# A clustered-attention mixer: packed one-hot transposes, a reordered attention loop, and a redistributed angle stage

**Profile.** How to read it: one execution, slowest core, us unless ns; L and a number is a source line. 1 busy time by engine, 2 the same in 40 slices (tenths; PEclk the granted TensorE clock), 3 DMA queues, 4 the chain that set the end, 5 groups by cost and what they waited for, 6 DMA issues and landing times.

```text
span 710.7 us, 11568 instructions
## 1 busy us (share of the span) xinstructions
PE 679.5 (96%) x4154; PEld 642.3 (90%) x4154; DVE 418.0 (59%) x697; ACT 331.6 (47%) x641; POOL 226.4 (32%) x164
## 2 busy tenths in 40 slices
PE   3899999999999998999999999999997999999998
PEld 3788898989898887889999999999996999999998
DVE  7498979888898988345202303412389834783133
ACT  3687878787978788524401201302345504421010
POOL 5549352534535374302500000100175502461000
PEclk9999999999999999999999999999999899999999
DMA  6364735435353451101300000100411100000022
GB/s 211 70 155 125 182 78 139 112 88 133 66 133 66 99 145 44 45 1 46 104 0 1 1 1 0 44 0 1 125 53 47 59 0 1 1 1 1 0 84 95
DMA packets 16016, 45.44 MB, mean 64 GB/s; under 512 B 2544, under 2 KB 4592, under 8 KB 15984
## 3 DMA queue, kind: packets, MB, share of 16 engines
q1 hardware_dynamic: 15984, 45.00, 23.4%
HBM read 24.15 MB, written 3.15 MB: 38 GB/s over the span
## 4 chain that ended last, share of the span: by engine, by line
PE 83%; DVE 11%; issue 3%; ACT 2%; DMA 0%; DVEq 0%; ACTq 0%
PE ps L457 17%; PE ps L458 17%; PE ps L459 17%; PE ps L494 7%; PE ps L502 5%; PE ps L486 4%; PE ps L503 4%; PE ps L487 4%; PE ps L467 3%; PE ps L478 2%; DVE pt_lo L1056 2%; PE ps L509 1%; DVE turn L1165 1%; DVE neg_max L1028 1%; DVE z_s L1170 1%
## 5 line engine op out<-in xcount | busy, mean ns | idle before, releaser
L1028 DVE TENSOR_REDUCE neg_max<-ps 128x1 f32<-128x768 f32 x96 | 91.5, 953 | 25.7 <-PE ps L487 22.8
L1056 DVE TENSOR_TENSOR pt_lo<-ps,pt_hi 128x384 fp32r<-128x384 f32 x192 | 97.4, 548 | 11.5 <-ACT pt_hi L758 11.1
L758 ACT ACTIVATE pt_hi<-ps 128x384 fp32r<-128x384 f32 x192 | 84.5, 489 | 38.0 <-PE ps L494 36.6
L783 ACT ACTIVATE prob<-ps,neg_max 128x768 f32<-128x768 f32 x96 | 86.8, 905 | 13.9 <-DVE neg_max L1028 12.6
L867 ACT ACTIVATE g_s<-ps 128x384 fp32r<-128x384 f32 x48 | 23.6, 492 | 139.4 <-PE ps L459 139.4
L459 PE MATMUL ps<-u_s,ch_s 128*128 128x384 f32 (+1 forms) x256 | 85.5, 334 | 0.0
L457 PE MATMUL ps<-u_s,ch_s 128*128 128x384 f32 (+1 forms) x256 | 85.5, 334 | 0.0
L458 PE MATMUL ps<-u_s,ch_s 128*128 128x384 f32 (+1 forms) x256 | 85.5, 334 | 0.0
L494 PE MATMUL ps<-ident,prob 128*128 128x128 f32 x576 | 83.1, 278 | 1.4 <-DVE pt_lo L1056 1.3
L494 PEld LDWEIGHTS ps<-ident,prob 128*128 128x128 f32 x576 | 66.8, 143 | 11.2 <-DVE pt_lo L1056 3.2
L502 PE MATMUL ps<-pt_lo,v_s 128*128 128x384 f32 x192 | 70.1, 365 | 4.8 <-DVE o_sum L1035 4.8
(11 more groups left out here) (142 smaller groups left out, 1516.1 us busy)
## 6 DMA issues: line engine op xcount, KB each, us to landing
stage<-ch_dram SPq DMA_DIRECT2D x9, 768.0 KB, 4.4
qa<-pair_s SPq DMA_DIRECT2D x30, 192.0 KB, 3.0
ka<-pair_s SPq DMA_DIRECT2D x30, 192.0 KB, 3.8
raw<-q_dram SPq DMA_DIRECT2D x8, 384.0 KB, 4.2
raw<-k_dram SPq DMA_DIRECT2D x8, 384.0 KB, 4.5
raw_v<-v_dram SPq DMA_DIRECT2D x8, 384.0 KB, 4.2
out_dram<-act_u SPq DMA_DIRECT2D x16, 192.0 KB, 1.9
qb<-pair_s SPq DMA_DIRECT2D x15, 192.0 KB, 3.4
```

The costliest lines, as they stand in the source:

```text
L758: return act.activation(o, i, ACT.Copy)
L783: act.activation(prob[:, slot, :].rearrange("p (c k) -> p c k", c=2), ps[:, 2 * slot:2 * slot + 2, 0:HS], ACT.Exp, bias=neg_max[:, s:s + 1 ...
L1028: dve.tensor_reduce(neg_max[:, s:s + 1], ps[:, 2 * slot2:2 * slot2 + 2, 0:HS], AX.XY, ALU.max, negate=True).then_inc(s_max, 1)
L1056: dve.tensor_tensor(pt_lo[at], ps[:, 4 + u, 0:HS].rearrange("p (k q) -> p k q", k=HT), pt_hi[at], ALU.subtract).then_inc(s_pt_lo, 1)
```

**Timings so far.**

- median of 3 runs: 712.58 us (711.97 to 712.86)
- the profiled execution: 712.5 us, span 710.7 us
- TensorE, matmul busy: 679.5 us, 96%
- DVE, ACT, POOL busy: 418.0, 331.6, 226.4 us
- chain that ended last: PE 83%, DVE 11%, issue 3%, ACT 2%
- 0 to 10 us: PE busy 3.56 us
- 10 to 15 us: PE busy 3.21 us
- 15 to 25 us: PE busy 5.70 us
- 620 to 660 us: PE busy 39.28 us
- 660 us to the end: PE busy 47.63 of 51 us

**Task.**

```python
# attention: batch 2, heads 8, seq 768, head_dim 64, 16 clusters per head
q_assign = argmax(einsum('bhsd,hcd->bhsc', q / |q|, c / |c|))
k_assign = argmax(einsum('bhsd,hcd->bhsc', k / |k|, c / |c|))
mask = q_assign[:, :, :, None] == k_assign[:, :, None, :]
attn = softmax(where(mask, q @ k.T / sqrt(D), -1e9))
x = (attn @ v) as [batch, seq, heads * head_dim]          # d_model = 512
# first mixer: token part 768 -> 256 -> 768, channel part 512 -> 1536 -> 512
u = x + (relu(x.T @ w_tok1) @ w_tok2).T
x = u + relu(u @ w_ch1) @ w_ch2
# second mixer
theta = x @ w_theta
y = w_tok_r @ (x * cos(theta)) + w_tok_i @ (x * sin(theta))
u = x + y
out = u + relu(u @ w_ch)
```

**Patch.** One-hots of both heads and both sides are packed into 128 columns, each 16 followed by 16 zeros, and six transposes in a pair do what 24 did. One ACT operation over all 128 partitions, with a scale and a bias for each partition, writes the rows to `oh_rows`, and four DMAs bring them to `qb` and `kb`. The argmax works in place in PSUM, in other steps. The similarities move to steps 2 and 11. The head sums come ahead of the low parts on DVE, and the denominators are prepared once for each head. At the start TensorE runs transposes that nobody reads, and its similarities wait for half of the centroid tiles. In the angle stage ACT does the first two of the five operations; POOL's products go to DVE, which reads x from PSUM. The sums of `mixed` for the third half use banks 0 to 3, and the last product alternates between two groups of banks.

```diff
-                onehot = sb(a1, "onehot", [P, 2, NT, 2, C], BF16)
+                onehot = sb(a1, "onehot", [P, NT, 2, 2, 2 * C], BF16)
+                oh_rows = sb(a1, "oh_rows", [P, S], F32R)
+                oh_scale = sb(a1, "oh_scale", [P, 1], F32)
+                oh_bias = sb(a1, "oh_bias", [P, 1], F32)
...
+        Y_BANK = ((4, 5, 6, 7), (4, 5, 6, 7), (0, 2, 1, 3), (4, 5, 6, 7))
...
+            def oh_in(p, j):
+                sp.wait_ge(s_oh_rows, p + 1)
+                for dst, side in ((qb, 0), (kb, 1)):
+                    r = j * D + side * 2 * C
+                    sp.dma_start(dst[D:D + C, j, :].bitcast(F32), oh_rows[r:r + C, :].bitcast(F32)
+                                 ).then_inc(s_oh_in[j], 16)
...
-            def z(n, s):
-                pool.wait_ge(s_x2t, n + 1)
-                pool.wait_ge(s_cos, n + 1)
-                for f in range(2):
-                    pool.tensor_tensor(wave[:, s, f, :], wave[:, s, f, :], wave[:, s, 2, :],
-                                       ALU.mult).then_inc(s_z32, 1)
...
+                groups = ps[:, bank, 0:24 * C].rearrange("p (t j s c) -> p t j s c", t=NT, j=2, s=2)
+                centroids = cen_t[:].rearrange("p b c -> p (b c)")[:, bass.ds(p * 2 * C, 2 * C)]
                 for t in range(NT):
-                    mm = pe.matmul(ps[:, bank, (side * NT + t) * 2 * C:(side * NT + t + 1) * 2 * C],
-                                   src[:, side, t * P:(t + 1) * P],
-                                   cen_t[:].rearrange("p b c -> p (b c)")[:, bass.ds(p * 2 * C, 2 * C)],
-                                   start=True, stop=True)
+                    mm = pe.matmul(groups[:, t, :, side, :], src[:, side, t * P:(t + 1) * P],
+                                   centroids.rearrange("p (j c) -> p j c", j=2), start=True, stop=True)
                 if side == 1 or first:
                     mm.then_inc(s_sims, 1)
-            def oh_transpose(j, side, bank=7):
-                rows = ps[D:D + C, bank, 0:HS].bitcast(BF16)
+            def oh_transpose(bank=7):
+                rows = ps[:, bank, 0:HS].bitcast(BF16)
...
                 for t in range(NT):
-                    mm = pe.transpose(rows[:, t * P:(t + 1) * P], onehot[:, side, t, j, :], identb[:])
+                    mm = pe.transpose(rows[:, t * P:(t + 1) * P],
+                                      onehot[:, t, :, :, :].rearrange("p j s c -> p (j s c)"), identb[:])
                 mm.then_inc(s_oh_t, 1)
...
-            def pair(p, first=False, last=False):
+            def pair(p, first=False, last=False, sims_after=True):
                 for s in range(12):
                     j, t = s // NT, s % NT
                     g = 12 * p + s
                     n = 4 * p + 2 * j
+                    prev = not (first and j == 0)
                     if not (last and s >= 10):
                         next_score(p, s + 2)
-                    if s == 0:
-                        pe.wait_ge(s_koh, 2 * p + 1)
-                        oh_transpose(1, 0)
-                    if s == 3 and not last:
+                    if s == 2 and not last:
+                        if first:
+                            sims(1, 0)
                         sims(p + 1, 1)
-                    prev = not (first and j == 0)
+                    if s == 7 and not last:
+                        pe.wait_ge(s_onehot, p + 3)
+                        oh_transpose()
+                    if (t == 2 and prev) or t == 5:
+                        pe.wait_ge(s_ot, n if t == 2 else n + 1)
+                        o_transpose()
                     pe.wait_ge(s_exp, g + 1)
                     for u in range(2):
                         if not (first and s == 0):
                             pe.wait_ge(s_pt_lo, 2 * g + u - 1)
                         transposes(g, s % 2, u)
-                    if s == 1:
-                        pe.wait_ge(s_qoh, 2 * p + 2)
-                        oh_transpose(1, 1)
-                    if s == 2 and not last:
-                        pe.wait_ge(s_koh, 2 * p + 2)
-                        sims(p + 1, 0)
-                    if s == 8 and not last:
-                        pe.wait_ge(s_onehot, p + 3)
-                        oh_transpose(0, 0)
-                    if s == 9 and not last:
-                        pe.wait_ge(s_qoh, 2 * p + 3)
-                        oh_transpose(0, 1)
-                    if (t == 2 and prev) or t == 5:
-                        pe.wait_ge(s_ot, n if t == 2 else n + 1)
-                        o_transpose()
+                    if s == 11 and sims_after:
+                        pe.wait_ge(s_oh_rows, p + 2)
+                        sims(p + 2, 0)
...
+            def idle_work(n):
+                for i in range(n):
+                    pe.transpose(ps[:, 1, (i % 4) * P:(i % 4 + 1) * P], ident[:], ident[:])
             pe.wait_ge(s_same_head, 4)
             pe.wait_ge(s_cen_dve, 1)
             pe.matmul(ps[:, 0, 0:H // 2 * C], same_head[:], cs[:, 0, :], start=True, stop=True).then_inc(s_cen_pe, 1)
-            pe.wait_ge(s_cen_t, 4)
+            pe.wait_ge(s_const, 7)
+            pe.wait_ge(s_oh_zero, 1)
+            idle_work(16)
+            pe.wait_ge(s_cen_t, 2)
             pe.wait_ge(s_q0_scaled, 1)
             sims(0, 0, src=raw0, first=True)
             pe.wait_ge(s_raw_k0, 16)
             sims(0, 1, src=raw0, bank=4, first=True)
-            pe.wait_ge(s_const, 7)
             for side in range(2):
+                idle_work(6)
                 pe.wait_ge(s_onehot, side + 1)
-                oh_transpose(0, side, bank=6 - side)
+                oh_transpose(bank=6 - side)
+            idle_work(6)
             next_score(0, 0, first_of_all=True)
             next_score(0, 1, first_of_all=True)
             pair(0, first=True)
-            with pe.Fori(1, NP - 1) as p:
+            with pe.Fori(1, NP - 2) as p:
                 pair(p)
-            pair(NP - 1, last=True)
+            pair(NP - 2, sims_after=False)
...
-                        mm = product(ps[:, 4 + d, 0:HS], z_s[:, t, f, 0, d * P:(d + 1) * P],
+                        mm = product(ps[:, Y_BANK[c][d], 0:HS], z_s[:, t, f, 0, d * P:(d + 1) * P],
...
-                    if c:
-                        pe.wait_ge(s_o, DT * (c - 1) + e + 1)
+                    if c == 0:
+                        pe.wait_ge(s_u2, 3 * DT)
+                    elif c == 1:
+                        pe.wait_ge(s_u2, 3 * DT + e + 1)
+                    else:
+                        pe.wait_ge(s_o, DT * (c - 2) + e + 1)
                     for d in range(DT):
-                        mm = product(ps[:, e, 0:HS], ch_s[:, d, 0, e * P:(e + 1) * P],
+                        mm = product(ps[:, 4 * (c % 2) + e, 0:HS], ch_s[:, d, 0, e * P:(e + 1) * P],
...
-            def query_rows(h, j, bank=7):
-                act.wait_ge(s_oh_t, 2 * h + 1)
-                copy(qb[D:D + C, j, :], ps[D:D + C, bank, 0:HS].bitcast(BF16)).then_inc(s_qoh, 1)
-            def mask_rows(h, j, bank=7):
-                act.wait_ge(s_oh_t, 2 * h + 2)
-                act.activation(kb[D:D + C, j, :], ps[D:D + C, bank, 0:HS].bitcast(BF16), ACT.Copy,
+            def query_rows_first():
+                act.wait_ge(s_oh_t, 1)
+                copy(qb[D:D + C, 0, :], ps[0:C, 6, 0:HS].bitcast(BF16)).then_inc(s_qoh, 1)
+            def mask_rows_first():
+                act.wait_ge(s_oh_t, 2)
+                act.activation(kb[D:D + C, 0, :], ps[2 * C:3 * C, 5, 0:HS].bitcast(BF16), ACT.Copy,
                                scale=BIG, bias=-BIG).then_inc(s_koh, 1)
+            def rows_out(p, bank=7):
+                act.wait_ge(s_oh_t, p + 2)
+                act.activation(oh_rows[:], ps[:, bank, 0:HS].bitcast(BF16), ACT.Identity, scale=oh_scale[:, 0:1],
+                               bias=oh_bias[:, 0:1]).then_inc(s_oh_rows, 1)
...
+            def turns(n):
+                act.wait_ge(s_th_pe, n + 1)
+                if n >= 1:
+                    act.wait_ge(s_r, n)
+                act.activation(turn[:, 0, :], ps[:, n % 2, :], ACT.Copy, scale=TWO_PI_INV,
+                               bias=MAGIC).then_inc(s_ang, 1)
+                act.wait_ge(s_ang, 2 * n + 1)
+                act.activation(turn[:, 0, :], turn[:, 0, :], ACT.Copy, bias=-MAGIC).then_inc(s_ang, 1)
             def waves(n):
                 s = n % 2
-                if n >= 2:
-                    act.wait_ge(s_z, 2 * (n - 1))
-                act.wait_ge(s_x2t_pe, n + 1)
-                copy(wave[:, s, 2, :], ps[:, 2 + s, :]).then_inc(s_x2t, 1)
-                if n == 0:
-                    weights_hi(W_R[2])
                 act.wait_ge(s_r, n + 1)
-                act.activation(wave[:, s, 0, :], turn[:, 1 + n % 2, :], ACT.Abs).then_inc(s_abs, 1)
-                act.activation(wave[:, s, 1, :], turn[:, 1 + n % 2, :], ACT.Sin)
+                act.activation(wave[:, s, 0, :], turn[:, 1 + s, :], ACT.Abs).then_inc(s_abs, 1)
```

(155 more changed lines are left out.)

80 lines of the change are left out of this document (43 added, 37 removed).

**After the run.** New time over old: 0.9889, so faster.

The changed kernel takes 704.59 us, the median of 4 runs (704.06 to 705.07), against 712.56 us before: a ratio of 0.9889, 95% interval 0.9872 to 0.9906. That is faster by 8.0 us, where 21.6 were forecast.

A forecast was written before the change was run, and what follows sets the result against it. TensorE was taken to bound the attention (busy 39.28 of 40 us), with DVE the next limit, and to wait for DVE in the angle stage. Sum: 712.6 - 11 - 7 - 3 - 0.5 = 691 us, range 682 to 702 us.

The forecast's parts named there:

- 0.5 for the end: Last products: the doubled banks at the end give about 0.5 us.
- 11 us net for the attention: Attention: fewer one-hot transposes and less waiting on TensorE, limited by DVE's spare 5 us in 40, save 11 us net.
- 12 to 18 us for the removed transposes: Attention, TensorE: removing 144 one-hot transposes, 0.085 us each or 0.74 us per group of six, gives 12 to 18 us.
- The wait for the sums: Attention, TensorE: the v product's wait for the head sums, 4.8 us, mostly goes.
- The risk that was named: Attention: one-hot rows reach the next pair's scores some 4 us late in seven pairs, about 719 us; chance of slower 0.04.
- The angle stage: Angle stage: TensorE waits for DVE; moving DVE operations to ACT and taking POOL's products saves 7 of 8.6 us.
- The opening: Opening: argmax in PSUM near 0.37 instead of 1.51 us, twice, earlier similarities, perhaps faster first scores: 3 us.

**Why the prediction was wrong.**

The prediction was 691 us with a range of 682 to 702; 704.59 us were measured. The direction was right. The sum had 11 us for the attention, 7 for the angle stage, 3 for the opening and 0.5 for the end.

- **The failed step: 11 us net for the attention, a sum in which the new places of three things cost nothing.** From the first scores to the token products the kernel took 282.2 us after and 279.1 before, so the attention lost 3.1 us. The main cause is the order in which three things were placed. The change puts the transposes of the head sums and the packed one-hot transposes ahead of the probability transposes of their step on TensorE, and the reduction of the sums ahead of the low parts on DVE. TensorE then stands before them, 8.3 and 5.2 us in all, while the probability transposes that ACT and DVE need stand behind, ready for about the last 0.5 us of a wait. With the three put back and nothing else changed, the kernel took 691.74 us (688.83 to 692.45), 12.9 us less; the head sums (two of the three) account for 6.6 us and the one-hots for 6.6 us, each of the two moved alone. In that kernel's profiled execution the stretch from the first scores to the token products took 267.0 us, 12.1 less than before: the 11 us of the forecast were there to be had. The prediction had read the wait of 4.8 us of the v product for the sums as a pure gain, and did not ask what the new place would make wait.
- **A term whose size stays open: 12 to 18 us for the removed transposes.** It used the busy time of the group over its count, 0.085 us for each, and the length of a group of six on the chain, 0.74 us. It counted 144; the kernels have 192 and 54, so 138 went. With the one-hot transposes of the kernel before done twice, 192 more cost 6.6 us, 0.034 us each, and by that price 138 are worth 5 us. But this leaves out what a group costs to start. With the three placements put back, the four steps of a pair that lost a group are 0.59, 0.79, 0.57 and 0.67 us shorter than before, and the step that got the packed group is 0.86 us longer: 1.8 us net a pair, which over eight pairs is 14 us (an estimate from these steps) and lies in the forecast range. Other changes touch these steps too, so neither is a clean price.
- **The wait for the sums.** It did go: 4.8 us before, and in the changed kernel TensorE waits only 1.3 us ahead of the v products, once, for a low part. It was paid for: with the transposes of the sums alone put back on TensorE the kernel took 702.55 us, with the reduction put back on DVE too 697.97. The reduction ahead of the low parts delays these, and they free the banks of the next transposes, which waited 11.3 us for them in the first of these runs and 3.0 us in the second.
- **The risk that was named: rows that reach the next scores late.** No such wait showed in the changed kernel. With the three placements put back and the similarities, the argmax and the transposes in the steps of the kernel before, it did: 4.6 us in five waits of up to 0.9 us, and 694.07 us against 691.74.
- **The angle stage: the size right, 7 us forecast; the reason not shown.** With that stage and the end alone the kernel took 704.34 us, 8.0 us of gain with the 0.5 of the end in it. The prediction had it that DVE's load is what counts. But with the products back on POOL, and no more load on DVE (busy for 28 of 50 us in both), 711.17 us were measured, and with two operations back on DVE 712.08 (of the 7.5 us lost there, 6.2 lie in or behind the stage). So neither half suffices, and DVE's sum of work is not the measure; DVE's lateness at one point is, since TensorE has one long wait there, for the last channel sums: 2.9 us with the two operations back, 3.5 with the products back, 5.1 in the kernel before, none in the changed one. Whether DVE is late by the length of a tile's loop through ACT, DVE and POOL, or by the three operations that took up to 3.4 us beside POOL's split of the weights (8.8 and 8.1 us more than their usual time, against 3.9 in the changed kernel), no run separates.
- **The opening: right, 3 us forecast.** The first scores start 3.3 us sooner. The argmax in PSUM has its part in that: the operation that took 1.51 us took 0.38. The transposes that nobody reads do not: without them the first scores start at the same 16.0 us. They help behind that point, in the 282.2 us from the first scores on; without them the kernel took 707.04 us, 2.5 us more. So the 3 us are right in size, and a part of what the opening brought is counted in the attention.

That the head-sum and the one-hot moves are both worth 6.6 us is chance: in the middle pairs they are worth 1.3 and 1.1 us a pair, and 2.4 together. What remains of a pair, 31.3 us against about 29.0 us that its steps would take at 2.41 and 1.61 us with two similarities of 1.3 us and one group of 0.7, was not settled: two other placements of DVE's work did not lower it.

**What to carry to other kernels.**

On an engine that runs its program in order, read the instructions behind a wait, not only the wait: six transposes moved ahead of those that two other engines wait for turned 0.74 us of waiting into 1.1 us in each of seven rounds. Side work that another engine feeds belongs behind the work that this other engine is waiting for. And a price by doing a thing twice is only that of one more in its group: here it gave 0.034 us an instruction where the steps that lost whole groups suggest more than twice as much.

**What the runs showed of the hardware.**

DVE operations with their tensors in SBUF took several times as long while POOL ran an operation of its own. In the changed kernel, timeline of 516 to 560 us:

```profile
518.30 3.51 POOL L260 TENSOR_TENSOR tok_r_s<-stage,tok_r_s 128x1536 fp32r<-128x1536 f32 x1 [10.00 <-ACT tok_r_s L772]
519.40 0.69 DVE L1196 SCALAR_TENSOR_TENSOR turn<-turn,ps 128x512 f32<-128x512 f32 x1 [1.30 <-ACT turn L922]
520.12 2.23 DVE L1198 SCALAR_TENSOR_TENSOR turn<-turn 128x512 f32<-128x512 f32 x1
```

The operation that reads one tensor from PSUM (L1196) ran at its usual 0.69 us beside POOL; the next, with both tensors in SBUF, took 2.23 instead of 0.69 us and ended 0.5 us after POOL did. With two angle operations back on DVE, one of 0.43 us (one tensor, from SBUF to SBUF) took 3.36 us beside the same kind of POOL operation. The Trainium skill, page "SBUF — State Buffer", section "Who interferes with whom", says that a DVE instruction with two inputs in SBUF contends with a GpSimd instruction that reads SBUF, that `tensor_scalar` can contend too, and that the ports which the two engines share are an exclusive lock; these numbers agree with it.

In the opening, 16 transposes of 128x128 in float32 that wrote nothing of use ran from 3.5 to 6.7 us, with nothing on TensorE before them but two products of 64 columns. In the profiled execution of the changed kernel the 24 similarity products behind them took 2.87 us; without the transposes they took 5.30 us. So transposes alone were enough to raise TensorE's clock there. They were not in every execution: in two others with the same opening the similarities took 5.17 us. In the changed kernel the clock fell again, to a granted 0.50 from 10 to 15 us, where six of the transposes took 1.28 us, 0.21 each; it was up again for the scores of 384 columns, 0.18 us each from 16.7 us on.

Without the transposes the scores took 0.32 us until 25.3 us, although the granted clock reads 1.00 for 15 to 25 us in that run. That is 1.2 columns a nanosecond against 2.1, so the lower and, nearly, the upper of the clock's two levels (1.2 and 2.4 GHz). The length of the matmuls told the clock where the column did not.

The wide ACT operation over 128 partitions with a scale and a bias for each took 1.00 us; each of the 16-partition copies it replaces took 0.81.
